# Matmul passes on 64-row halves of the array, denominators added by transfers

**Trace summary.** One profiled execution on the slowest core, in us unless ns is written; L12 is line 12 of the kernel. 1 busy time (PEld: TensorE's weight loads), 2 busy tenths in 40 slices (PEclk: granted clock), 3 DMA queues, 4 the chain that ended last, 5 costly groups with the idle time before them and its releaser, 6 DMA issues.

```text
span 1362.7 us, 18865 instructions
## 1 busy us (share of the span) xinstructions
PE 1331.4 (98%) x7064; PEld 1208.0 (89%) x7064; DVE 1228.6 (90%) x1522; ACT 1067.6 (78%) x1432; POOL 369.7 (27%) x212
## 2 busy tenths in 40 slices
PE   6999999999999999999999999999999999999977
PEld 6889899899899899899899899899899899899977
DVE  8778988999999998998999999999998998889998
ACT  4578887887888788787887888788787887788986
POOL 0534232332313223132332323223132331200111
PEclk9999999999999999999999999999999999999989
DMA  9200201102121120211102121120211102001000
GB/s 247 76 33 17 65 16 57 42 1 71 27 72 27 32 68 0 72 28 56 43 1 72 28 71 28 31 69 1 70 28 57 39 1 63 28 12 28 12 8 18
DMA packets 46587, 58.49 MB, mean 43 GB/s; under 512 B 5024, under 2 KB 34210, under 8 KB 46496
## 3 DMA queue, kind: packets, MB, share of 16 engines
q1 hardware_dynamic: 46288, 57.06, 14.1%
q10 hardware_dynamic: 144, 0.23, 0.1%
q0 software_dynamic: 64, 0.00, 0.0%
HBM read 39.18 MB, written 16.52 MB: 41 GB/s over the span
## 4 chain that ended last, share of the span: by engine, by line
PE 90%; DVE 3%; ACT 3%; issue 2%; DMA 1%; SPq 0%; DVEq 0%; ACTq 0%
PE ring L428 50%; PE acc L461 39%; ACT work L661 1%; ACT work L669 1%; ACT work L658 0%; ACT work L659 0%; DVE work L966 0%; DVE work L959 0%; ACT work L653 0%; DVE work L989 0%; DVE work L953 0%; SPq L344 0%; DVE work L850 0%; DVE work L980 0%; DVE u L947 0%
## 5 line engine op out<-in xcount | busy, mean ns | idle before, releaser
L461 PE MATMUL acc<-out_w,work 128*128 128x192 f32 x2048 | 365.4, 327 | 4.5 <-DVE work L989 4.5
L461 PEld LDWEIGHTS acc<-out_w,work 128*128 128x128 f32 x2048 | 340.7, 191 | 9.5 <-DVE work L989 4.8
L428 PE MATMUL ring<-yt,in_w 128*128 128x512 f32 (+1 forms) x1360 | 333.6, 386 | 8.7 <-DMA yt<-ys 7.0
L658 ACT ACTIVATE work<-ring,coef 128x512 f32<-128x512 f32 (+1 forms) x256 | 171.5, 670 | 187.6 <-PE ring L428 187.6
L428 PEld LDWEIGHTS ring<-yt,in_w 128*128 128x128 f32 x1360 | 246.6, 190 | 53.1 <-issue 7.6
L461 PE MATMUL acc<-out_w,u 128*128 128x192 f32 x1536 | 282.8, 327 | 1.2 <-DVE u L947 1.2
L802 POOL TENSOR_TENSOR mixed<-mixed,prod 128x768 f32<-128x768 f32 (+1 forms) x90 | 192.2, 2135 | 329.6 <-DVE work L973 323.2
L428 PE MATMUL ring<-xt,gate_w 128*128 128x512 f32 (+1 forms) x1020 | 262.4, 387 | 0.7 <-DVE xt L907 0.5
L461 PEld LDWEIGHTS acc<-out_w,u 128*128 128x128 f32 x1536 | 255.8, 190 | 7.0 <-DVE u L947 1.5
L428 PE MATMUL ring<-xt,val_w 128*128 128x512 f32 (+1 forms) x1020 | 251.7, 377 | 0.0
L428 PEld LDWEIGHTS ring<-xt,val_w 128*128 128x128 f32 x1020 | 185.1, 188 | 35.1
(11 more groups left out here) (77 smaller groups left out, 880.7 us busy)
## 6 DMA issues: line engine op xcount, KB each, us to landing
window<-in_x_dram SPq DMA_DIRECT2D x14, 960.0 KB, 5.2
out_dram<-zsb SPq DMA_DIRECT2D x15, 384.0 KB, 2.6
x_turned<-blocks SPq DMA_DIRECT2D x52, 96.0 KB, 2.0
y_turned<-y_stage SPq DMA_DIRECT2D x52, 96.0 KB, 2.0
xt<-x_turned SPq DMA_DIRECT2D x13, 256.0 KB, 2.6
xt<-x_turned SPq DMA_DIRECT2D x26, 128.0 KB, 2.8
yt<-y_turned SPq DMA_DIRECT2D x13, 256.0 KB, 3.0
yt<-y_turned SPq DMA_DIRECT2D x26, 128.0 KB, 2.9
```

Source lines behind the costliest of these rows:

```text
L428: last = nc.tensor.matmul(dst, wt[:, c], xs[:, 0:n], start=at == 0, stop=at == 4)
L461: last = nc.tensor.matmul(dst, src[:, n * P:(n + 1) * P], w[:, i, :], start=i == 0 and n % 2 == 0, stop=i == last_i and n % 2 == 1, skip_g ...
L658: nc.scalar.activation(den(n), h, ACT.Abs, scale=coef[:, 6:7])
```

**Starting point.**

| | before |
|---|---|
| time, median of 2 runs | 1366.0 us |
| the profiled execution: its span | 1362.7 us |
| TensorE matmuls, busy | 1331.4 us (98%), 7064 instructions |
| TensorE weight loads, busy | 1208.0 us (89%), 7064 instructions |
| VectorE, busy | 1228.6 us (90%) |
| ScalarE, busy | 1067.6 us (78%) |
| GpSimd, busy | 369.7 us (27%) |
| granted TensorE clock, 100 to 1300 us | 1.00 |
| bytes moved by transfers | 58.49 MB, mean 43 GB/s |

**Reference program.**

```python
# 1. causal mixing of the last 7 tokens, per head; softmax over K=7; x is (2, 4096, 192)
w = softmax(weight_gen)                       # (2, 4096, 8, 7)
x = einsum('bshk,bskhg->bshg', w, unfolded_x).reshape(8192, 192)
# 2. first feed-forward part, d_ff 1536
x = (sigmoid(x @ w_gate) * (x @ w_val)) @ w_out
# 3. second feed-forward part, d_ff 2048
h = x @ w_in
P = a[0] + a[1]*h + a[2]*h**2 + a[3]*h**3
Q = 1 + abs(b[0])*abs(h) + abs(b[1])*h**2
return (P / (Q + 1e-6)) @ w_out2
```

**Modification.** Every product is worked in half passes of 64 rows, one on the upper and one on the lower half of the array, issued in turns and each with its own PSUM bank. A first-layer product of 192 rows has 3 x 3 = 9 half passes (three 64-row parts, each high x high, low x high, high x low); two products (gate and value, or two neighbours of the last part) share 9 pairs, where two products had 10 passes. The 64-row rest of the two products lies in one tile (`rest1_w`, `rest2_w`). A unit has a first part of 6 pairs (`1A`, `2A`) and a second part of 3 pairs (`1B`, `2B`), in which the halves swap banks after a wait. The second products are half passes too, two steps for one unit before. The ring is two tiles of two banks. The square is scaled by the root of b[1] on ScalarE, and GpSimd's queue issues a transfer that adds it to the absolute value; VectorE's `denominator` is gone (in the last block GpSimd adds). The orders of ScalarE, VectorE and TensorE are new.

```diff
-QUARTER = "a1212bXaYb221abb"
-TAIL_QUARTER = "a1112222bbabaXbY"
-A_LAG = 1
-B_LAG = 8
+QUARTER = "1A b 1B b b a 1A a 1B 1A b 1B X Y 2A a 2B 2A b 2B a a b b a b".split()
+FIRST_TAIL = "b b b b b b 2A b 2B 2A b 2B".split()
+TAIL = "2A b 2B b 2A b 2B b b b b b".split()
+A_LAG = 2
+B_LAG = 16
...
-        ring = [ctx.enter_context(nc.psum_tensor(f"ring{b}", [P, T], F32)) for b in range(BANKS)]
+        ring = [ctx.enter_context(nc.psum_tensor(f"ring{b}", [P, 2, T], F32)) for b in range(2)]
...
-            def first_product(dst, w, src, i, n):
-                c = slice(i * P, (i + 1) * P)
-                passes = [(w[0], src[0]), (w[1], src[0]), (w[0], src[1]), (w[2], src[2]), (w[2], src[3])]
-                for at, (wt, xs) in enumerate(passes):
-                    last = nc.tensor.matmul(dst, wt[:, c], xs[:, 0:n], start=at == 0, stop=at == 4)
-                return last
+            TOP, LOW = slice(0, DB), slice(DB, P)
+            def first_part(unit, bank_top, w_top, c_top, bank_low, w_low, c_low, w_rest, c_rest, src, n):
+                for at, (h, xs) in enumerate(upper_passes(src)):
+                    nc.tensor.matmul(bank_top, w_top[h][TOP, c_top], xs[TOP, 0:n], start=at == 0, stop=False,
+                                     skip_group_check=True)
+                    nc.tensor.matmul(bank_low, w_low[h][LOW, c_low], xs[LOW, 0:n], start=at == 0, stop=False,
+                                     skip_group_check=True)
+                for h, xs in lower_passes(src):
+                    top = nc.tensor.matmul(bank_top, w_rest[h][TOP, c_rest], xs[TOP, 0:n], start=False, stop=False,
+                                           skip_group_check=True)
+                    low = nc.tensor.matmul(bank_low, w_rest[h][LOW, c_rest], xs[LOW, 0:n], start=False, stop=False,
+                                           skip_group_check=True)
+                top.then_inc(s_first_top, 1)
+                low.then_inc(s_first_low, 1)
+            def second_part(unit, bank_top, w_top, c_top, bank_low, w_low, c_low, src, n):
+                for at, (h, xs) in enumerate(upper_passes(src)):
+                    if at == 0:
+                        pe.wait_ge(s_first_low, firsts[unit] + 1)
+                    top = nc.tensor.matmul(bank_low, w_low[h][TOP, c_low], xs[TOP, 0:n], start=False, stop=at == 2,
+                                           skip_group_check=True)
+                    if at == 0:
+                        pe.wait_ge(s_first_top, firsts[unit] + 1)
+                    low = nc.tensor.matmul(bank_top, w_top[h][LOW, c_top], xs[LOW, 0:n], start=False, stop=at == 2,
+                                           skip_group_check=True)
+                return top, low
...
-            def second_product(acc, w, src, i, last_i, blocks):
-                for n in range(blocks):
-                    dst = acc[:, n // 2, n % 2 * D:(n % 2 + 1) * D]
-                    last = nc.tensor.matmul(dst, src[:, n * P:(n + 1) * P], w[:, i, :],
-                                            start=i == 0 and n % 2 == 0, stop=i == last_i and n % 2 == 1,
-                                            skip_group_check=True)
-                return last
+            def half_of_second_product(acc, w, src, i, last_i, blocks, half, done_top, done_low, unit):
+                swapped = (i + half) % 2
+                n_bank = blocks // 2
+                for n in range(n_bank):
+                    for part, rows in enumerate((TOP, LOW)):
+                        b = (part ^ swapped) * n_bank + n
+                        dst = acc[:, b // n_bank, n * D:(n + 1) * D]
+                        if half == 1 and n == 0:
+                            pe.wait_ge(done_low if part == 0 else done_top, unit + 1)
+                        last = nc.tensor.matmul(dst, src[rows, b * P:(b + 1) * P], w[rows, i, :],
+                                                start=i == 0 and half == 0 and n == 0,
+                                                stop=i == last_i and half == 1 and n == n_bank - 1,
+                                                skip_group_check=True)
+                        if part == 0:
+                            top = last
+                return top, last
...
+            def terms(n):
+                p, half = divmod(n, 2)
+                act.wait_ge(s_h, 2 * (p + 1))
+                wait(act, s_g, p - 3)
+                nc.scalar.activation(den(n), bank("2", p, half), ACT.Abs, scale=coef[:, 6:7])
+                nc.scalar.activation(sqr(n), bank("2", p, half), ACT.Square, scale=coef[:, 8:9]).then_inc(s_abs, 1)
...
             def rsqrt(q):
-                act.wait_ge(s_q, 2 * q + 2 - late_until(2 * q + 1))
-                wait(act, s_late_q, late_until(2 * q + 1))
+                if 2 * q < LATE_PAIR:
+                    act.wait_ge(s_added, 16 * (2 * q + 2))
+                else:
+                    act.wait_ge(s_late_q, 2 * q + 2 - LATE_PAIR)
...
-            def denominator(p):
-                if not 0 <= p < N2 // 2 or late(p):
-                    return
-                dve.wait_ge(s_abs, 2 * p + 2)
-                nc.vector.scalar_tensor_tensor(out=den(2 * p, 2), in0=sqr(2 * p, 2), scalar=coef[:, 7:8],
-                                               in1=den(2 * p, 2), op0=ALU.mult, op1=ALU.add).then_inc(s_q, 1)
...
+            def add_square(p):
+                if not 0 <= p < LATE_PAIR:
+                    return
+                pool.wait_ge(s_abs, 2 * p + 2)
+                pool.dma_start(den(2 * p, 2), sqr(2 * p, 2), accum_op=ALU.add).then_inc(s_added, 16)
```

More of the change, by code:

```diff
@@ L77, in tokens, with x_here, y_here @@
         return BLOCKS[j] * P
-    NK = 4 * NCH + OFF2 + 4
-    LAST = 4 * (NCH - 1) + 1
+    NK = 4 * NCH + OFF2 + 3
+    TAIL_AT = 4 * NCH + 1
     def units(k):
-        return TAIL_QUARTER if k >= LAST else 'a1212bXab221abbX' if k == 3 else QUARTER
-    halves = [("X", 0, 0), ("X", 0, 1)]
-    for k in range(NK):
[L88 to L92, removed]
-                ones += 1
[L94 to L102, removed]
+        if k < TAIL_AT:
+            return QUARTER
+        return FIRST_TAIL if k == TAIL_AT else TAIL
+    def x_here(k):
+        return k % 4 == 3 and k > 3 and k // 4 + 1 < NCH and k // 4 + 1 not in TURNED
+    def y_here(k):
+        return k % 4 == 0 and 1 <= k // 4 <= NCH and k // 4 - 1 not in TURNED
+    order = [("X", 0)]
+    for k in range(NK):
+        ones, pairs = 3 * k, 2 * (k - OFF2)
+        for unit in units(k):
+            if unit == "1A":
+                if ones < N1:
+                    order.append(("1", ones))
+                ones += 1
+            elif unit == "2A":
+                if 0 <= pairs < N2 // 2:
+                    order.append(("2", pairs))
+                pairs += 1
+            elif unit == "X" and x_here(k):
+                order.append(("X", k // 4 + 1))
+            elif unit == "Y" and y_here(k):
+                order.append(("Y", k // 4 - 1))
+    place = {u: n for n, u in enumerate(order)}
+    firsts = {u: n for n, u in enumerate(u for u in order if u[0] in "12")}
     with ExitStack() as ctx:
@@ L115, in bank @@
         def bank(u, i, half=0):
[L116 to L122, removed]
+            j = i // F1 if u == "1" else 2 * i // F2 if u == "2" else i
+            return ring[place[u, i] % 2][:, half, 0:tokens(j)]
+        gate_w = [sb(f"gate_w{n}", [P, F1 * P], F32R) for n in range(2)]
+        val_w = [sb(f"val_w{n}", [P, F1 * P], F32R) for n in range(2)]
+        rest1_w = [sb(f"rest1_w{n}", [P, F1 * P], F32R) for n in range(2)]
+        in_w = [sb(f"in_w{n}", [P, F2 * P], F32R) for n in range(2)]
+        rest2_w = [sb(f"rest2_w{n}", [P, F2 * P // 2], F32R) for n in range(2)]
         out1_w = sb("out1_w", [P, F1, D])
@@ L185, in moe_kernel, with add_piece @@
         pieces, at = [], 0
[L186 to L194, removed]
+        def add_piece(loads, hi, lo, c0, n):
+            nonlocal at
+            pieces.append((loads, hi[:, c0:c0 + n], lo[:, c0:c0 + n], work[:, at:at + n]))
+            at += n
+        pieces_of = {"1": [0] * F1, "2": [0] * F2}
+        c0 = 0
+        for n in (256, 512, 768):
+            for w, dst in ((w_gate, gate_w), (w_val, val_w)):
+                add_piece([(slice(0, DA), w[0:DA, c0:c0 + n])], dst[0], dst[1], c0, n)
+            add_piece([(slice(0, DB), w_gate[DA:D, c0:c0 + n]), (slice(DB, P), w_val[DA:D, c0:c0 + n])],
+                      rest1_w[0], rest1_w[1], c0, n)
+            pieces_of["1"][c0 // P:(c0 + n) // P] = [len(pieces)] * (n // P)
+            c0 += n
+        c0 = 0
+        for n in (1024, 1024):
+            add_piece([(slice(0, DA), w_in[0:DA, c0:c0 + n])], in_w[0], in_w[1], c0, n)
+            lower = w_in[DA:D, c0:c0 + n].rearrange("p (f a t) -> a p f t", a=2, t=P)
+            add_piece([(slice(0, DB), lower[0]), (slice(DB, P), lower[1])], rest2_w[0], rest2_w[1], c0 // 2, n // 2)
+            pieces_of["2"][c0 // P:(c0 + n) // P] = [len(pieces)] * (n // P)
```

(173 more changed lines are left out.)

373 lines of the change are left out of this document (156 added, 217 removed).

**Forecast.** TensorE, busy all the time from 400 to 600 us, was taken to bound the kernel through the spacing of its matmuls. The sum was 1366 - 72 + 14 = 1308 us, range 1282 to 1350.

**Effect.** Change in run time: +7.5%.

The changed kernel took 1468.7 us (median of 2 runs, 1468.19 to 1469.26) against 1366.0 us: a ratio of 1.0752, 95% interval 1.0721 to 1.0783. It became slower by 103 us, where a time shorter by 58 us was forecast. Lines of the kernel (L1071 and so on) are those of the changed kernel's file, unless a line is said to be of the kernel before.

What follows compares the result with a forecast made beforehand.

Steps and rivals of the forecast that it cites:

- The half passes run side by side: TensorE: 180 pairs replace 180 of a block's 200 first-layer passes, each in one full pass's time; 4.5 us a block, kernel 72 us.
- A giving back of 2 to 5 ns on every pair: TensorE: two issues and two weight loads per pair cost 2 to 5 ns on some 400 pairs a block, 13 to 32 us.
- The rival: Weight loads of both halves follow one another, 107 ns each; second-layer pairs take 214 ns, kernel about 1480 us; slower 0.14.
- The adding transfers are issued a quarter ahead of their use: Transfers adding the square were said to be issued a quarter before use; no time was put on them.
- VectorE loses 163 us of denominators: VectorE drops 128 denominators of 1273 ns, 163 us; it was not the limit, so this only makes room.
- ScalarE keeps its 1067.6 us: ScalarE's busy time stays 1067.6 us; with shorter quarters its share rises to some 82%.
- The quarter of 18.7 us: Quarters were forecast at about 18.7 instead of 20.4 us.
- Waits in the ring: Waits inside units and a ring of two double banks that ScalarE must empty faster cost perhaps 5 us.
- the tail: The kernel's tail was to cost about nothing.

**Why the prediction was wrong.**

The prediction put the new time at 1308 us: 72 us saved by 9 pairs of half passes for 10 passes, 14 us given back to issue, waits and weight loads. Its own terms for the giving back were 13 to 32 and 5 us, which make 18 to 37 and not 14, so its sum should have been 1312 to 1331 us. The kernel took 1468.7 us. The step that failed is that the adding transfers would be issued a quarter ahead of their use, so that nobody waits for them. The main cause of the slowdown is the wait for the adding transfers in ScalarE's in-order queue: with as many transfers, of 69% of the size, between tiles that nobody waits for, and the sum left out, the kernel took 1407.8 us, and with GpSimd adding instead, everything computed, 1412.1 us. That is 57 to 61 of the 103 us. With GpSimd's mixing steps each made to wait for a VectorE operation, the same transfers cost 162 us (1560.6 us with them, 1398.6 us with transfers and sum left out); there they were issued later and ScalarE waited for them 155.9 us.

- *The half passes run side by side; 20 passes a block saved, 4.5 us.* Right in mechanism. A pair takes 228 ns where a full pass took 226, and quarters without a stall take 19.50 us in place of 20.47: 3.9 us a block, which would be 62 us over 16 blocks, had no quarter stalled (a quarter is a fourth of a block's work).
- *A giving back of 2 to 5 ns on every pair, 13 to 32 us.* The difference between the 4.5 us a block that were forecast and the 3.9 us measured makes 10 us over 16 blocks, a little under the low end.
- *The rival, weight loads of the two halves one after the other, 1480 us.* Its time came within 12 us by luck, for its mechanism is refuted: pairs of the second layer stand 162 ns apart, as single matmuls did, with two loads in each. Its 107 ns for one load is in no run here. The Trainium skill states in TensorEngine Tiling (Array Packing), Key Properties, that different tiles can load weights and multiply in parallel; the trace agrees, with 162 and 228 ns a pair.
- *The adding transfers are issued a quarter ahead of their use.* This step failed, and it is the main one; the sum had no term for it. ScalarE makes the last square of a quarter as the last but one of its activations there, and the reciprocal root that needs the sum is its second activation of the next quarter: the transfer has a few microseconds and not a quarter. In one quarter the transfer was issued at 688.73 us, ScalarE stood ready for the root at 693.4 and started it at 697.36; the sigmoid behind it came late, the gated product behind that too, and TensorE stood still 3.2 us. Over the kernel ScalarE waited 82 us in 59 waits, with landings of 512 KB taking 4.5 to 8.6 us, median 4.9. The longest waits, nine of over 3 us, came where the load of a window of x (960 KB) ran beside the transfer. No run issued the transfers a quarter ahead, so what the change would take then was not measured. The Trainium skill has a formula for a transfer from GpSimd's queue in DMA: Bandwidth & Descriptors, Anatomy of one DMA — SWDGE (gpsimd) path, 2.0 us plus bytes / 436e3. An estimate by it for 512 KB is 3.2 us. The landings measured here, with an addition in them and at times other transfers beside them, are longer, and the measurement decides.
- *VectorE loses 163 us of denominators, and that only makes room.* Its busy time fell by 42 us only, from 1228.6 to 1186.3. Before, GpSimd's mixing steps waited for VectorE's Newton steps and polynomial, so that they fell mostly beside operations that read PSUM; the change dropped these waits. VectorE operations with both inputs in SBUF now often meet the mixing: the low part of y took 2076 ns in place of 684, the quotient 1558 in place of 1225, while the polynomial, which reads PSUM, kept its time (716 for 710 ns). Such an operation stands in front of the polynomial that empties the banks. With transfers and sum left out, tying the mixing to VectorE again gained 35 us (1433.3 to 1398.6). How much of the changed kernel's own 103 us this makes was not measured, since the same pacing also delays the transfers there. The Trainium skill states in its GPSIMD Engine Reference, Specifications, that GpSimd's SBUF interfaces are shared with VectorE, with contention for VectorE instructions with two SBUF inputs. The trace agrees, with 2076 ns for 684 with two SBUF inputs and 716 for 710 with PSUM read.
- *ScalarE keeps its 1067.6 us and stands at some 82%, with room.* As a share that was near (161.7 of 200 us from 400 to 600 us, 81%), as an argument not. Its busy time rose to 1102.9 us; 14 more table loads of 1.28 us ahead of sigmoids (77 for 63) are 18 us of that. The quarter of 18.7 us was also a slip: 81.6 less 4.5 us a block, over four, is 19.3. What counted was the longest piece of ScalarE work between two sigmoids. With ScalarE's root moved one sigmoid later, next to the squaring of its result, the kernel took 1681.2 us, though the wait for transfers was nearly gone (7.7 us).
- *Waits in the ring some 5 us, the tail about nothing.* TensorE waited 77.6 us for banks of the ring: 59.8 for the gated product and 17.8 for the polynomial. In the changed kernel the start (to the first output copy) is 15.9 us longer, the 13 blocks behind it 48.9 us, and the end (from the fourteenth copy) 39.8 us. With the transfers between tiles that nobody waits for these are 11.3, 5.4 and 26.3 us. A stall also costs clock: after TensorE stood still 3.2 us the granted clock was 0.50 for the next 3 us, that is 1.2 in place of 2.4 GHz, and pairs stood 0.43 us apart in place of 0.23. The mean granted clock fell from 0.996 to 0.966; by an estimate from these means the lower level held for 100 of 1467 us, where it had held for 11 of 1363.

What stays open: with no wait for transfers 33 to 42 us of loss remain, and the saving of some 60 us is not collected. With sum and transfers left out and the mixing paced (1398.6 us), the start is 11.7 us longer than before, 13 blocks are 1.9 us shorter, where 3.9 us on each would be 50, and the end is 23.1 us longer. TensorE is idle 24.4 us of that start and 27.9 of that end, where it was idle 14.3 and 17.0, so its idle time makes more than half of what start and end lose. In the end it waits mostly for VectorE's quotients, 11.0 us in 8 waits where it had been 4.5 in one; no experiment took these waits away. The new orders, in which four products of the last part come close together, are a candidate that was only argued. The hand-over of both gate and value banks at once is no likely one: alone in the kernel before it cost 2.9 us.

**What to carry to other kernels.**

When work leaves a busy engine for a transfer, follow one result from its last input to its first use in the order of every in-order queue on the way: a producer at the end of one round and a user at the start of the next leave a transfer hardly any time, however long the round is. Where TensorE is busy all the time through tight orders, a saving on it is collected only if all other engines keep the new pace in every round, also in those with extra work; look for the largest piece of work between two operations that free a bank, not for the busy share. And a wait in GpSimd's order can be there for the sake of VectorE's speed, so price what it kept apart before dropping it.

**What the runs showed of the hardware.**

- Two 64-row half passes on the two halves of the array, each with its own weights and bank, take the time of one full pass: 228 ns at 512 columns against 226, and 162 ns a pair in the second layer against 162. The second weight load of a pair costs nothing visible there.
- An adding transfer of 512 KB between SBUF tiles took 4.9 us in the median from issue to landing, 4.5 to 8.6 us, the longest of them beside a load of 960 KB that was issued 1.1 us later; the same sum on GpSimd took 2.4 us.
- A VectorE operation on 128 x 1024 fp32 with both inputs in SBUF took 1.2 to 1.3 us alone and up to 2.8 us beside a GpSimd operation; two operations with one input in PSUM kept 683 and 748 ns beside it.
- After TensorE had stood still for 3.2 us the granted clock was 0.50 for the next 3 us, and pairs of half passes stood 0.43 us apart in place of 0.23.
